# Two tokens a partition: the first query and key loads in longer runs, turned by head

### What is the reference?

```python
scores = scale * np.matmul(q_c, k_c.transpose(0, 1, 2, 4, 3))      # chunks of 64
scores = scores - np.max(scores, axis=-1, keepdims=True)
attn = np.exp(scores)
attn = attn / (np.sum(attn, axis=-1, keepdims=True) + 1e-09)
x = np.matmul(attn, v_c)                       # to rows of 512 (8 heads x 64)

rms = np.sqrt(np.mean(x * x, axis=-1, keepdims=True) + 1e-06)
xn = x / rms * rms_g
g = xn @ w_gate                                # 512 -> 1536
x = (g * (1.0 / (1.0 + np.exp(-g))) * (xn @ w_val)) @ w_out

h = x @ w_in                                   # 512 -> 2048
return (h * np.clip(h + 3.0, 0.0, 6.0) / 6.0) @ w_out2
```

### Which lines change?

The first eight units fetch two tokens onto a partition, so that a head's run in memory is 512 bytes; two units share the 128 partitions, 64 each. TensorE turns them by head, 8 transposes of 64x128 for each of q and k in place of 4 of 128x128, and the copy to `qkT` becomes four copies of 64x256, one for each pair of head parity and token parity. The raw weights of the gate, value and third product are fetched by 256 neighbouring columns, in runs of 1 KB, in one load in place of two; the blocks are then picked by views, the slots hold a high and a low half that are each contiguous, and `wc_scratch` is read in contiguous rows. For the two output weights the rows that a unit takes change (neighbouring blocks of rows in place of distant ones), not their run.

```diff
-    qk_first = at("qk_first", [P, NQ, 2, D], F32, U0 + 8192)
+    qk_first = at("qk_first", [P, NQ // 2, 2, 2 * D], F32, U0 + 8192)
...
+    def quarters_of(u):
+        raw = blocks_of(u, 0)
+        if by_columns(u):
+            quarters = raw.rearrange("p (k l h n) -> p h k l n", k=2, l=2, h=2)
+            return [quarters[:, i // 2, i % 2] for i in range(4)]
+        return [raw[:, i * 256:(i + 1) * 256] for i in range(4)]
...
     def slot_of(i):
-        return wr[:, i * 3584:(i + 1) * 3584].rearrange("p (o l n) -> p o l n", o=NO, l=2)
+        return wr[:, i * 3584:(i + 1) * 3584].rearrange("p (l x) -> p l x", l=2)
+
+    def weight_in(i, o, l, kt):
+        b = PLACE[o]
+        first = b % 2 * 512 + kt * 256 + b // 2 * P if b < 4 else b * 256 + kt * P
+        return slot_of(i)[:, l, first:first + P]
...
             for c in range(2):
-                sp.dma_start(qk_first[c * CH:(c + 1) * CH, n, which, :].rearrange("t (h d) -> t h d", d=DH),
-                             src[2 * p + c, :, t * CH:(t + 1) * CH, :].rearrange("h t d -> t h d")).then_inc(loaded[n], 16)
+                first = n % 2 * CH + c * TB
+                sp.dma_start(qk_first[first:first + TB, n // 2, which, :].rearrange("u (h x) -> u h x", h=H),
+                             src[2 * p + c, :, t * CH:(t + 1) * CH, :].rearrange("h (u t) d -> u h (t d)", t=2)).then_inc(loaded[n], 16)
...
-            by_half = blocks_of(u, 0).rearrange("p (h k) n -> p h k n", h=2)
-            cols = (w_gate, w_val)[u % 2].rearrange("(k p) (h f n) -> h f p k n", p=P, h=2, n=P)
-            for h in range(2):
-                sp.dma_start(by_half[:, h].rearrange("p k (l n) -> p (k l) n", l=2), cols[h, u // 2]).then_inc(w_raw_loaded_a[u % 2], 16)
+            cols = (w_gate, w_val)[u % 2].rearrange("(k p) (f n) -> f p k n", p=P, n=2 * P)
+            sp.dma_start(blocks_of(u, 0).rearrange("p (k n) -> p k n", k=KD), cols[u // 2]).then_inc(w_raw_loaded_a[u % 2], 16)
...
+    def rows_first(n):
+        return slice(n % 2 * CH, (n % 2 + 1) * CH)
+
+    def turned_pairs(n, i, half, t):
+        by_head = turn_bank(n)[t * CH:(t + 1) * CH, i, :].rearrange("p (j e c u) -> p e c j u", j=HJ, e=2, c=2)
+        return by_head[:, half]
+
+    def tokens_to(i, half, t):
+        by_token = qkT[half * CH:(half + 1) * CH, i, :].rearrange("p (c j u t) -> p t c j u", c=2, j=HJ, t=2)
+        return by_token[:, t]
...
-                by_batch = turn_bank(n)[:, i, :].rearrange("p (c j t) -> p j c t", c=2, j=HJ)
-                for j in range(HJ):
-                    tr = pe.transpose(by_batch[:, j], qk_first[:, n, i, j * P:(j + 1) * P], ident[:, :])
+                rows = rows_first(n)
+                for h in range(H):
+                    tr = pe.transpose(turn_bank(n)[:, i, h * CH:(h + 1) * CH], qk_first[rows, n // 2, i, h * P:(h + 1) * P], ident[rows, rows])
...
-            act.activation(qkT[:, 1, :], turn_bank(n)[:, 1, :], ACT.Copy).then_inc(k_transposed, 1)
+            for half in range(2):
+                for t in range(2):
+                    copied = act.activation(tokens_to(1, half, t), turned_pairs(n, 1, half, t), ACT.Copy)
+            copied.then_inc(k_transposed, 1)
...
-            dve.tensor_copy(qkT[:, 0, :], turn_bank(n)[:, 0, :]).then_inc(q_transposed, 1)
+            for half in range(2):
+                for t in range(2):
+                    copied = dve.tensor_copy(tokens_to(0, half, t), turned_pairs(n, 0, half, t))
+            copied.then_inc(q_transposed, 1)
...
-            pool.dma_start(slot_of(i)[:, :, LO].bitcast(F32), wc_dram[i]).then_inc(slot_loaded[i], 16)
+            pool.dma_start(slot_of(i)[:, LO].bitcast(F32), wc_dram[i]).then_inc(slot_loaded[i], 16)
```

More of the change, by code:

```diff
@@ L71, in chunked_attention_then_two_ffns @@
     wb_dram = nc.dram_tensor("wb_scratch", [P, NO, KB, 256], F32).ap()
-    wc_dram = nc.dram_tensor("wc_scratch", [8, P, NO, 256], F32).ap()
+    wc_dram = nc.dram_tensor("wc_scratch", [8, P, NO * 256], F32).ap()
     wd_dram = nc.dram_tensor("wd_scratch", [P, NO, KC, 256], F32).ap()
@@ L95, in chunked_attention_then_two_ffns @@
     v_c = at("v_c", [P, H, DH + 1], F32, U0 + 91136)
[L98 to L101, removed]
+    w_raw_a = at("w_raw_a", [P, 2, 4 * 256], F32, U0 + 82944)
+    w_sum_a = at("w_sum_a", [P, 3 * 256], F32, U0 + 91136)
+    w_sum_b = at("w_sum_b", [P, 3 * 256], F32, TAIL + 18496)
+    w_raw_b = at("w_raw_b", [P, 2, NO * 256], F32, TAIL)
     w_raw_d = at("w_raw_d", [P, 2, 2, D], F32, TAIL + 14336)
@@ L406, in chunked_attention_then_two_ffns @@
     PLACE = (0, 4, 5, 6, 2, 1, 3)
-    PARTS = (slice(0, 4), slice(4, 7))
+    PARTS = (slice(0, 4 * 256), slice(4 * 256, NO * 256))
     def part_no(u, part):
@@ L414, in blocks_of, with by_columns, sums_of @@
         if u < UA2:
-            return w_raw_a[:, u % 2] if part == 0 else (w_sum_b if u == 1 else w_sum_a)[:, :, :]
+            return w_raw_a[:, u % 2] if part == 0 else (w_sum_b if u == 1 else w_sum_a)[:, :]
         return w_raw_b[:, u % 2, PARTS[part]]
-    def slot_of(i):
-        return wr[:, i * 3584:(i + 1) * 3584].rearrange("p (o l n) -> p o l n", o=NO, l=2)
+    def by_columns(u):
+        return u < UB or UC <= u < UD
+    def quarters_of(u):
[4 more added lines that the diff above has]
+        return [raw[:, i * 256:(i + 1) * 256] for i in range(4)]
+    def sums_of(u):
+        three = blocks_of(u, 1).rearrange("p (i n) -> p i n", i=3)
+        return [three[:, i].rearrange("p (l n) -> p l n", l=2) if by_columns(u) else three[:, i] for i in range(3)]
+    def slot_of(i):
+        return wr[:, i * 3584:(i + 1) * 3584].rearrange("p (l x) -> p l x", l=2)
[3 more added lines that the diff above has]
+        return slot_of(i)[:, l, first:first + P]
     def block_of(ph, o):
@@ L433, in split_place @@
     def split_place(ph, i):
-        return slot_of(i).rearrange("p o l n -> p l o n") if ph == 1 else block_of(ph // 2, i)
+        return slot_of(i) if ph == 1 else block_of(ph // 2, i)
     def parts_to(u, part):
-        return slot_of(u % UA2)[:, PARTS[part]]
+        return slot_of(u % UA2)[:, :, PARTS[part]]
     def raw_loaded(u):
-        return (w_raw_loaded_a[u % 2], 32 * (u // 2 + 1)) if u < UA2 else (w_raw_loaded_b[u % 2], 32 * ((u - UA2) // 2 + 1))
+        first = 0 if u < UA2 else UA2
+        loads = sum(1 if by_columns(u2) else 2 for u2 in range(first + u % 2, u + 1, 2))
+        return (w_raw_loaded_a if u < UA2 else w_raw_loaded_b)[u % 2], 16 * loads
     def staged(u):
@@ L660, in load_raw @@
                 src, f = ((w_gate, w_val)[u % 2], u // 2) if u < UB else (w_in2, u - UC)
-                cols = src.rearrange("(k p) (h f n) -> h f p k n", p=P, h=2, n=P)
-                for h in range(2):
-                    sp.dma_start(by_half[:, h].rearrange("p k (l n) -> p (k l) n", l=2), cols[h, f]).then_inc(w_raw_loaded_b[u % 2], 16)
+                cols = src.rearrange("(k p) (f n) -> f p k n", p=P, n=2 * P)
+                sp.dma_start(blocks_of(u, 0).rearrange("p (k n) -> p k n", k=KD), cols[f]).then_inc(w_raw_loaded_b[u % 2], 16)
             elif u < UC:
+                by_half = blocks_of(u, 0).rearrange("p (h k n) -> p h k n", h=2, k=2)
                 for i in range(2):
-                    sp.dma_start(by_half[:, :, i], w_out.rearrange("(k p) (h n) -> k p h n", p=P, h=2)[u - UB + i * KB]).then_inc(w_raw_loaded_b[u % 2], 16)
+                    sp.dma_start(by_half[:, :, i], w_out.rearrange("(k p) (h n) -> k p h n", p=P, h=2)[2 * (u - UB) + i]).then_inc(w_raw_loaded_b[u % 2], 16)
             else:
                 for i in range(2):
-                    sp.dma_start(w_raw_d[:, u % 2, i], w_out2.rearrange("(k p) n -> k p n", p=P)[u - UD + i * KC]).then_inc(w_raw_loaded_b[u % 2], 16)
+                    sp.dma_start(w_raw_d[:, u % 2, i], w_out2.rearrange("(k p) n -> k p n", p=P)[2 * (u - UD) + i]).then_inc(w_raw_loaded_b[u % 2], 16)
         def stage(u):
@@ L680, in stage @@
                 dst = wd_dram[:, :, u - UD, :]
-            sp.dma_start(dst, w_raw_b[:, u % 2]).then_inc(w_staged[u % 2], 16)
+            staged_raw = w_raw_b[:, u % 2]
+            sp.dma_start(dst, staged_raw if UC <= u < UD else staged_raw.rearrange("p (o n) -> p o n", o=NO)).then_inc(w_staged[u % 2], 16)
         def operands_of(m, st):
@@ L1016, in up_product @@
             dst = bank(m, st, ROLE[o])
-            place = slot * 3584 + PLACE[o] * 512
-            w = wr[:, place:place + 512].rearrange("p (l k n) -> p l k n", l=2, k=2)
             for kt in range(2):
-                mm = three_passes(dst, w[:, HI, kt], w[:, LO, kt], tx[:, o, HI, kt], tx[:, o, LO, kt],
+                mm = three_passes(dst, weight_in(slot, o, HI, kt), weight_in(slot, o, LO, kt), tx[:, o, HI, kt], tx[:, o, LO, kt],
                                   OPENS[o] and kt == 0, kt == 1, OPENS[o])
@@ L1158, in load_first_k @@
             for c in range(2):
-                act.dma_start(qk_first[c * CH:(c + 1) * CH, n, 1, :].rearrange("t (h d) -> t h d", d=DH),
```

(20 more changed lines are left out.)

### What does the profiler show before the change?

The page is one execution under the profiler, slowest core; times in us unless marked ns, Lnnn a source line. Parts: engine busy times, 40 slices in busy tenths (PEclk is TensorE's granted clock), DMA queues, the critical chain, the costliest instruction groups (busy, mean ns, idle before and its releaser), DMA issues.

```text
span 1637.1 us, 29677 instructions
## 1 busy us (share of the span) xinstructions
PE 1601.3 (98%) x11308; PEld 1567.7 (96%) x11310; DVE 1041.6 (64%) x1433; ACT 859.0 (52%) x1341; POOL 789.3 (48%) x779
## 2 busy tenths in 40 slices
PE   7799999999999999999999999999999999999999
PEld 5688999999999999999999999999999999999999
DVE  5877877868655554854454776665666775455454
ACT  5676776655544444544444565554655644434432
POOL 2753544457866664432320387687576630231231
PEclk9999999999999999999999999999999999999999
DMA  9786877545465556989997756657558986776674
GB/s 176 175 192 162 202 175 185 165 129 181 152 238 189 207 198 233 349 307 325 325 318 273 258 202 236 231 181 253 203 184 279 369 278 202 225 225 206 211 229 135
DMA packets 336190, 366.88 MB, mean 224 GB/s; under 512 B 187312, under 2 KB 299696, under 8 KB 332848
## 3 DMA queue, kind: packets, MB, share of 16 engines
q1 hardware_dynamic: 319744, 334.16, 64.7%
q0 software_dynamic: 8800, 28.85, 5.1%
q10 hardware_dynamic: 7504, 1.97, 0.8%
HBM read 200.80 MB, written 164.10 MB: 223 GB/s over the span
## 4 chain that ended last, share of the span: by engine, by line
PE 83%; DMA 4%; SPq 3%; ACT 3%; issue 3%; DVE 2%; POOL 2%; ACTq 0%; DVEq 0%; POOLq 0%
PE bx L1008 14%; PE by L1008 13%; PE bx L1010 13%; PE bx L1009 13%; PE by L1010 13%; PE by L1009 13%; DMA hl_b<-h_scratch 2%; SPq L595 1%; PE att L977 1%; PE att L986 1%; PE att L933 1%; DMA hl_d<-u_scratch 1%; DVE tx L1558 1%; PE att L956 1%; SPq L602 1%
## 5 line engine op out<-in xcount | busy, mean ns | idle before, releaser
L1008 PE MATMUL bx<-tx,wr 128*128 128x384 f32 x840 | 285.7, 340 | 9.4 <-DVE tx L1558 5.6
L1008 PE MATMUL by<-tx,wr 128*128 128x384 f32 x840 | 285.9, 340 | 2.0 <-DVE wr L1572 1.2
L1010 PE MATMUL by<-tx,wr 128*128 128x384 f32 x840 | 281.3, 335 | 0.0
L1009 PE MATMUL by<-tx,wr 128*128 128x384 f32 x840 | 281.2, 335 | 0.0
L1010 PE MATMUL bx<-tx,wr 128*128 128x384 f32 x840 | 281.2, 335 | 0.0
L1009 PE MATMUL bx<-tx,wr 128*128 128x384 f32 x840 | 281.2, 335 | 0.0
L1610 DVE TENSOR_TENSOR hl_d<-hl_d 128x1536 fp32r<-128x1536 f32 x84 | 146.5, 1779 | 91.8 <-ACT hl_d L1304 91.7
L1931 POOL DMA_DIRECT2D out_dram<-ot x128 | 70.2, 557 | 248.3 <-DVE ot L1633 245.8
L1610 DVE TENSOR_TENSOR hl_b<-hl_b 128x1152 fp32r<-128x1152 f32 x84 | 118.9, 1429 | 109.2 <-ACT hl_b L1304 108.5
L1304 ACT ACTIVATE hl_d<-hl_d 128x1536 fp32r<-128x1536 f32 x84 | 123.3, 1486 | 113.0 <-DMA hl_d<-u_scratch 113.0
L1008 PEld LDWEIGHTS bx<-tx,wr 128*128 128x128 f32 x840 | 157.9, 188 | 15.0 <-DVE tx L1558 8.0
(11 more groups left out here) (206 smaller groups left out, 3758.1 us busy)
## 6 DMA issues: line engine op xcount, KB each, us to landing
hl_d<-u_scratch SPq DMA_DIRECT2D x84, 768.0 KB, 4.5
hl_b<-h_scratch SPq DMA_DIRECT2D x84, 576.0 KB, 5.8
u_scratch<-ut SPq DMA_DIRECT2D x48, 576.0 KB, 3.7
h_scratch<-ht SPq DMA_DIRECT2D x36, 576.0 KB, 3.5
u_scratch<-ub SPq DMA_DIRECT2D x96, 192.0 KB, 3.2
u_scratch<-ub SPq DMA_DIRECT2D x48, 384.0 KB, 2.5
h_scratch<-vb SPq DMA_DIRECT2D x72, 192.0 KB, 3.1
h_scratch<-vb SPq DMA_DIRECT2D x36, 384.0 KB, 3.0
```

The lines of the kernel that those rows point to most:

```text
L1008: pe.matmul(dst, w_hi, m_hi, start=start, stop=False, skip_group_check=not opens)
L1009: pe.matmul(dst, w_hi, m_lo, start=False, stop=False, skip_group_check=not opens)
L1010: return pe.matmul(dst, w_lo, m_hi, start=False, stop=stop, skip_group_check=not opens)
```

### How long did it take before?

| | |
|---|---|
| median of 3 runs | 1632.48 us (1631.77 to 1633.53) |
| the profiled execution's own time | 1638.92 us |
| its span in the profile | 1637.1 us |
| TensorE busy | 1601.3 us (98%) |
| VectorE busy | 1041.6 us (64%) |
| ScalarE busy | 859.0 us (52%) |
| GpSimd busy | 789.3 us (48%) |
| hardware DMA queue q1, share of 16 engines | 64.7% |
| DMA packets | 336190, of them 187312 under 512 bytes |

### What was expected?

In the first 40 us the prediction took TensorE not to hold the kernel; a loop of attention units precedes the first product. Sum: 1632.5 - 3 (late data) + 5.5 (longer copies) = 1635.0 us, range 1630.0 to 1640.0 us.

### Did it help?

About level: a run takes 0.40% more time than it did.

The kernel became slower: 1641.0 us median (1636.6 to 1643.1, 6 runs) against 1633.4 us for the kernel before (1631.8 to 1634.4, 6 runs), a ratio of 1.0040 with a 95% interval of 1.0020 to 1.0059. The profiled execution took 1641.4 us (span 1639.6 us), close to that median; the profiled execution of the kernel before, at 1638.9 us, was itself 5.5 us above its median. So the two spans, 2.5 us apart, don't show the loss in full, and the start of the program is compared place by place instead.

A forecast was written before the change was run, and what follows sets the result against it.

The forecast's parts named there:

- the likeliest case: Whole kernel: no change within 0.2%, at 1635.0 us; chance 0.45, against 0.17 faster and 0.38 slower.
- the strongest way to slower: First units: the loop takes all of ScalarE's 8.3 us and gives back only 2.5 us of waits, 1638.3 us.
- The copies: First eight units: four copies take 1.64 us, adding 0.95 us on VectorE and 1.04 us on ScalarE a unit.
- ScalarE's copy of k lies in the loop of a unit: First eight units: k of the next unit is copied before this one's exponentials; +8.3 us on ScalarE, VectorE's +7.6 partly hidden.
- On an engine with room there: First units: transposes become twice as many on TensorE, which was said to have room; no time was added.
- The 5 to 6 us for the longer loop: First eight units: two thirds of the added copy time, +7.6 and +8.3 us, show up; 5.5 us in the sum.
- later stalls: Ahead of 60 us: stalls on weights that arrive a little sooner absorb 1 to 2 us.
- The 3 us that late data were to give back: First 40 us: waits of 1.7 us (v_first), 0.9 us (qk_first), about 2 us (second v pair); at most 4 us gained.
- The end of the first warming matmuls: Start of the kernel: warming matmuls run until 7.2 us, so the first unit can't start earlier.
- The weights: Later loads: 1 KB weight runs and plainer staging move transfers that TensorE hardly waits for; no time was counted.

### Why was the prediction wrong about the size, and what cost the time?

The main cause of the loss is TensorE's clock. In the first 40 us the changed kernel makes TensorE wait for the exponentials (0.2 to 1.4 us in each of the first five units), and its granted clock falls to 0.50 (1.2 GHz) from about 17 to 34 us in one profile and to 44 us in another. With warming matmuls, whose results nobody reads, put into those waits and into the three longest that follow, and nothing else altered, the clock stayed at 1.00 (2.4 GHz) up to 80 us and the kernel took 1633.0 us; the change without them took 1639.8 us in the same round, and the kernel before 1633.6 us. Without the four copies the clock does not fall either: the changed kernel with one copy each for q and k, which leaves out the sorting of tokens, had the clock at 1.00 from 20 to 60 us and took 1634.8 us, against 1634.6 us for the kernel before in its round.

Point by point:

- **The forecast.** 1635.0 us, with the same time within 0.2% as the likeliest case and 1638.3 us as the strongest way to slower, in a range up to 1640.0 us. Measured: 1641.0 us, and 1639.8 us in a second round, with a ratio of 1.0033 (1.0019 to 1.0047). It was slower; the first median lies just above the range and the second just inside it. That the times came out at the upper end of the range is luck, since the clock, which made the loss, stands nowhere in the sum.
- **The copies: right in size.** Four copies of 256 elements were put at 1.64 us. They take 1.73 us on VectorE and 1.61 us on ScalarE, against 0.69 and 0.60 us for one of 512. The Trainium skill (VectorE: DVE Perf Modes, the section on the fixed extra latency per instruction) says of VectorE and ScalarE operations that read SBUF that one large tile pays a latency once, and many small tiles pay it for each; its cycle table has a fixed part for VectorE's reads from PSUM too. By that table, (120 + 256) / 0.96 ns each, four would take 1.57 us, an estimate; the trace shows 1.73 us, a tenth more.
- **ScalarE's copy of k lies in the loop of a unit: right.** Transposes, copy of k, exponentials, transposes of the probabilities and scores follow one another without a gap of note. With one copy a turn takes 3.75 us, with four 4.92 us at full clock. VectorE's copy of q ends before the scores can start, so it was hidden altogether, where the forecast said partly.
- **"On an engine with room there": the step that failed.** TensorE's idle time in the units was taken as free, so that neither sixteen transposes nor longer waits had a price. With the four copies of the change the idle time had one: as long as the waits stayed empty the clock fell, and at 0.50 the turn took 6.44 us in place of 4.92 us, because the transposes of q and k went from 1.21 to 1.97 us, those of the probabilities from 0.66 to 1.12 us and the scores from 0.69 to 1.13 us. The sum had no term for this. The sixteen transposes by themselves were free, as forecast: with one copy each they stayed at 1.21 us, and no loss was measured. The profile of before already showed a short fall in this stretch: 0.91 from 20 to 40 us, with 0.50 from 28 to 30 us.
- **The 5 to 6 us for the longer loop: right at the first product, too much for the whole.** At full clock, with the waits filled, the first product started at 45.6 us with the longer copies and at 39.5 us with one copy each, 6.1 us apart. But 300 us on, at the last store of x, the two were only 1.0 us apart (339.7 and 338.7 us), and the times were not to be told apart from that of the kernel before. The forecast said that later stalls would absorb 1 to 2 us of the delay and then left that out of its sum, 1632.5 - 3 + 5.5; about 5 us were absorbed. With the low clock the last store came at 345.9 us. So of the 7.2 us by which the change is late there against the kernel with one copy, 1.0 us goes with the copies and 6.2 us with the clock, by one profile of each.
- **The 3 us that late data were to give back: not in the time.** TensorE's waits for v (1.7 us) and for q (0.9 us) did vanish in the change. But with one copy each, at full clock, a wait of 0.7 us for q was back, and the ratio was 1.0006 (0.9988 to 1.0023), though the first product started 2.9 us earlier than in the profile of before. By the profiles 1.0 us of that goes with the loads and transposes: with those of before and the new weights alone the first product started at 40.5 us, at full clock as well. The end of the first warming matmuls, before which no unit can start, was put at 7.2 us; the first transposes came at 7.59 us in the kernel before and at 7.07 us with one copy each.
- **The weights: right.** They were to move nothing that TensorE waits for, and with the weight part of the change alone the ratio was 0.9995 (0.9979 to 1.0010).

Open: why the clock fell so early and for so long in the change, and only briefly when four copies of the same size were put into the kernel before (0.91 from 20 to 40 us, 1632.1 us). The length of the waits does not tell the two apart: there TensorE waited 7.2 us for the exponentials in the first 40 us, up to 1.6 us at a time, and in the change 5.4 us, up to 1.4 us. There the copies were shorter (1.53 and 1.34 us), and the transposes and loads were the old ones; no run told these apart. That the loss needs the copies is shown by the kernel with one copy each; that it passes through the clock by the one whose waits were filled with warming matmuls. How much of the fall the sixteen transposes bring on was not tried.

### What carries over to other kernels?

A wait on TensorE in a stretch where it isn't the bottleneck can still cost time, if the clock falls after it and TensorE's pieces are links of the chain there: read the granted clock of the stretch beside the busy share, since a lower clock raises the busy share (here 17.25 in place of 15.27 us of 20, at 0.65 in place of 0.91). When a change lengthens a link on another engine, look at what TensorE does meanwhile, and give it something to do (here 56 warming matmuls in all took 6.8 us off). And judge a delay at the start by a landmark some hundred us on: 6 us at the first product became 1 us at the last store of x. Which later waits took it in was not followed.

### What did the runs show that was not expected?

- The clock fell although no wait of TensorE was long. In the first profile of the change the longest in the first 40 us, apart from the start, was 1.4 us (it ended at 14.8 us); the fall came some 2 us after its end. Waits of up to 1.6 us, with the four copies in the kernel before, brought the clock down for only some 3 us.
- Filling TensorE's waits in the units alone with warming matmuls moved the low stretch from 17 to 34 us to about 43 to 50 and 57 to 64 us, and the last store of x came at 345.7 us in place of 345.9 us. A partial cure showed nothing at that place; filling the three later waits too took 6 us off.
- Four copies took longer in the change (1.73 and 1.61 us) than in the kernel before (1.53 and 1.34 us), though all are of 64x256. A single one lasts nearly the same, by the medians 0.41 to 0.42 us on VectorE and 0.39 to 0.40 us on ScalarE; in the kernel before each starts before the one ahead of it has ended, since four together take less than four times one. In the change source and destination can lie on different halves of the partitions, and runs of 32 neighbouring elements are read in place of every other element; which of these it is was not tried.
- Longer runs did not empty the queues in proportion. In the first 40 us the packets fell from 27150 to 21993 while the bytes rose from 7.06 to 7.56 MB, and the DMA share stayed at 1.14 and 1.05 (before 1.18 and 1.06).
